# Gated scan with two feed-forward layers: the order of one DMA queue, a second place for raw output weights, and the places of sums and of the first result's read

### What is the reference?

```python
# x, f_logit: [2, 6080, 256]; w_in: [256, 2048]; w_out: [2048, 256] (one pair of each per layer)
f = lower_bound + (1 - lower_bound) * sigmoid(f_logit)
for t in range(6080):
    h = f[:, t] * h + (1 - f[:, t]) * x[:, t];  y[:, t] = h
y = y.reshape(12160, 256)
z = maximum(y @ w_in1, 0) ** 2 @ w_out1
h = z @ w_in2
out = where(h > 0, h, exp(minimum(h, 0)) - 1) @ w_out2
```

### What does the change do?

In phases 0 and 1 SyncE's queue issues, in each step, the load for a coming step first and the store of sums (`keep_sums`) with the raw input weight load later. Layer 1's raw output weights alternate between `w_raw` and a part of `z_raw`. GpSimd's sums of layer 2 go ahead of its part in making inputs, and ScalarE splits sums in place "b" and not "c". The first two residuals of input weights go from GpSimd to VectorE. At the start, the loads of x on ScalarE's queue go ahead of the lower bounds, and the raw weights of pair 1 ahead of x of batch 0. The result of phase 0 is read at place "a" of step 1, not at "c" and "d". Cut to the core:

```diff
@@ -255,6 +254,12 @@
...
             return t.rearrange("p (x m) -> p x m", m=P)
+        def w_slot(layer, p):
+
+            if layer == 1 and p % 2:
+                return z_raw[:, 1, 0].rearrange("p (j d) -> p j d", d=D)
+            return w_raw[:, :, :]
+
         def sums_new(p):
@@ -285,7 +290,7 @@
...
         def wr_count(layer, p):
-            return W_LOADS[1] * (p + 1) if layer == 1 else W_LOADS[1] * PAIRS + W_LOADS[2] * (p + 1)
+            return W_LOADS[1] * (p // 2 + 1) if layer == 1 else W_LOADS[1] * PAIRS // 2 + W_LOADS[2] * (p + 1)
         block = ctx.enter_context(nc.Block())
@@ -320,11 +325,7 @@
             def raw_in_done(layer, p):
-                v = PAIRS * (layer - 1) + p
-                if v < 2:
-                    sp.wait_ge(raw_lo_first, v + 1)
-                else:
-                    sp.wait_ge(raw_lo, v - 1)
+                sp.wait_ge(raw_lo, PAIRS * (layer - 1) + p + 1)
             def load_raw_in(layer, p):
...
@@ -347,15 +348,19 @@
...
                 v = PAIRS * (layer - 1) + p
-                if v >= 1:
-                    sp.wait_ge(w_lo, v)
+                o = w_slot(layer, p)
                 if layer == 1:
-                    sp.dma_start(w_raw[:, :, :], wout1_v[:, 2 * p:2 * p + 2, :]).then_inc(wr_loaded, DMA_INC)
+                    if p == 1:
+                        sp.wait_ge(scanned0, CH * B)
+                    if p >= 2:
+                        sp.wait_ge(w_lo, p - 1)
+                    sp.dma_start(o, wout1_v[:, 2 * p:2 * p + 2, :]).then_inc(wr_loaded[p % 2], DMA_INC)
                     return
+                sp.wait_ge(w_lo, PAIRS - 1 if p == 0 else v)
                 for j in range(2):
                     for c in range(CH):
-                        sp.dma_start(w_raw[:, j, c * P:(c + 1) * P].rearrange("p (a e) -> p a e", e=SQ),
-                                     wout2_v[:, 2 * p + j, :, c, :]).then_inc(wr_loaded, DMA_INC)
+                        sp.dma_start(o[:, j, c * P:(c + 1) * P].rearrange("p (a e) -> p a e", e=SQ),
+                                     wout2_v[:, 2 * p + j, :, c, :]).then_inc(wr_loaded[0], DMA_INC)
             def keep_q(layer, p):
...
@@ -436,42 +441,47 @@
...
                     if known(ph.order, 0):
+                        if p == PAIRS - 1:
+                            load_q(ahead(p + 1))
                         if p >= 1:
+                            if p < PAIRS - 1:
+                                load_raw_out(1, p + 1)
+                            keep_q(1, p)
+                            if 2 <= p < 5:
+                                load_f(1, p - 1)
+                                load_x(1, p - 1)
+                            if p == 6:
+                                load_f(2, 0)
+                                load_x(2, 0)
                             keep_sums(1, p - 1)
...
                                 load_raw_in(2, p + 3 - PAIRS)
-                            load_raw_out(1, p)
-                            keep_q(1, p)
-                        if p >= 2 and p < 5:
-                            load_f(1, p - 1)
-                            load_x(1, p - 1)
-                        if p == 6:
-                            load_f(2, 0)
-                            load_x(2, 0)
-                        if p >= PAIRS - 2:
-                            load_q(nxt)
                         continue
                     if known(ph.order, 1):
+                        if p < PAIRS - 1:
+                            load_q(ahead(p + 1))
+                        else:
+                            load_sums(ahead(p + 1))
+                            load_s(ahead(p + 1))
+                        if p in (1, 4, 6):
+                            load_f(2, (p + 1) // 2)
+                            load_x(2, (p + 1) // 2)
+                        if p >= 1:
+                            keep_w2(p - 1)
+                        load_raw_out(2, p)
+                        keep_q(2, p)
                         if p == 0:
...
                                 load_raw_in(2, p + 1)
-                            keep_w2(p - 1)
-                        load_raw_out(2, p)
-                        if p in (1, 4, 6):
-                            load_f(2, (p + 1) // 2)
-                            load_x(2, (p + 1) // 2)
-                        keep_q(2, p)
-                        if p < PAIRS - 2:
-                            load_q(nxt)
-                        else:
-                            load_sums(nxt)
-                            load_s(nxt)
                         continue
+                    if known(ph.order, 2) and p == 0:
+                        load_sums(ahead(1))
+                        load_s(ahead(1))
                     if known(ph.order, 2) and p == 0:
...
@@ -499,13 +509,14 @@
...
             load_rows(f_logit, 0, 0, S, xa[:, 0].rearrange("p n s -> p (n s)"), f0_loaded[0])
+            load_raw_in(1, 1)
             load_rows(x, 0, 0, S, xb[:, 0].rearrange("p n s -> p (n s)"), x0_loaded[0])
-            load_raw_in(1, 1)
             load_raw_out(1, 0)
...
             keep_q(1, 0)
+            load_raw_out(1, 1)
             load_raw_in(1, 3)
...
@@ -549,10 +560,8 @@
...
                     pe.wait_ge(q_loaded[pr.par()], DMA_INC * (pr.p // 2 + 1))
-                elif pr.p < 2:
-                    pe.wait_ge(raw_lo_first, pr.p + 1)
                 else:
-                    pe.wait_ge(raw_lo, pr.p - 1)
+                    pe.wait_ge(raw_lo, pr.p + 1)
                 if pr.p == 0 and known(pr.phase.order, 1):
...
@@ -775,7 +784,8 @@
...
                     act.wait_ge(scanned0, CH * B)
-                    act.wait_ge(raw_lo, PAIRS - 2)
+                    act.wait_ge(raw_lo, PAIRS)
+                    act.wait_ge(w_lo, PAIRS)
                     act.wait_ge(sums_lo, PAIRS)
...
@@ -805,14 +815,14 @@
...
             def weights_hi_out(layer, p):
-                act.wait_ge(wr_loaded, wr_count(layer, p))
+                act.wait_ge(wr_loaded[p % 2 if layer == 1 else 0], wr_count(layer, p))
                 if layer == 1:
...
                     o = wout2[:, p % 2, :, 0, :]
-                nc.scalar.activation(o, w_raw[:, :, :], ACT.Copy).then_inc(w_hi, 1)
+                nc.scalar.activation(o, w_slot(layer, p), ACT.Copy).then_inc(w_hi, 1)
             def hosted(ph, p, place):
@@ -822,7 +832,7 @@
...
                         quarters_hi(1, p + 1)
-                    if place == "c":
+                    if place == "b":
                         sums_hi_of(1, p)
...
@@ -832,9 +842,9 @@
...
                 before = phase_before(ph)
-                if before.layer == 1 and at == (1, "c"):
+                if before.layer == 1 and at == ((1, "a") if ph.plain() else (1, "c")):
                     keep_z(before, 1)
-                if before.layer == 1 and at == (1, "d"):
+                if before.layer == 1 and at == ((1, "a") if ph.plain() else (1, "d")):
                     keep_z(before, 0)
...
@@ -1009,11 +1019,11 @@
...
             load0(f_logit, 1, xa[:, 1], f0_loaded[1], range(2, G))
+            load0(x, 1, xb[:, 1], x0_loaded[1], range(2, G))
             with nc.allow_non_contiguous_dma(reason="256 values"):
...
                     act.dma_start(lb[:, c:c + 1], lb_v[c]).then_inc(lb_loaded, DMA_INC)
-            load0(x, 1, xb[:, 1], x0_loaded[1], range(2, G))
             act.wait_ge(carried, 1)
...
@@ -1021,8 +1031,8 @@
...
             split0(1, 1)
+            quarters_hi(1, 1)
             gates0(0)
-            quarters_hi(1, 1)
             pr0, pr1 = pair_of(first(0), 0), pair_of(first(0), 1)
...
@@ -1123,7 +1133,7 @@
...
                     dve.wait_ge(sums_lo, 2 * PAIRS)
-                    dve.wait_ge(raw_lo, 2 * PAIRS - 2)
+                    dve.wait_ge(raw_lo, 2 * PAIRS)
                 else:
...
@@ -1139,7 +1149,7 @@
...
                 t = wout1[:, 2 * p:2 * p + 2] if layer == 1 else wout2[:, p % 2]
-                nc.vector.tensor_tensor(t[:, :, 1, :], w_raw[:, :, :], t[:, :, 0, :].bitcast(F32),
+                nc.vector.tensor_tensor(t[:, :, 1, :], w_slot(layer, p), t[:, :, 0, :].bitcast(F32),
                                         ALU.subtract).then_inc(w_lo, 1)
...
@@ -1244,7 +1254,7 @@
...
                 if early(s):
-                    dve.wait_ge(raw_lo, PAIRS - 3)
+                    dve.wait_ge(raw_lo, PAIRS - 1)
                     dve.wait_ge(sums_lo, PAIRS - 1)
...
@@ -1320,17 +1330,19 @@
...
             turn0(1, xa, z_raw, f0_loaded, f0_turned)
-            turn0(1, xb, y_raw, x0_loaded, x0_turned)
             dve.wait_ge(lb_loaded, DMA_INC * CH)
...
             nc.vector.tensor_scalar(mid[:, :], lb[:, :], 0.5, 0.5, ALU.mult, ALU.add).then_inc(consts_done, 1)
+            turn0(1, xb, y_raw, x0_loaded, x0_turned)
             gate0(1, 0)
             scan0(1, 0)
+            quarters_lo(1, 0)
+            lo0(1, 0)
             gate0(1, 1)
-            lo0(1, 0)
             scan0(1, 1)
...
             lo0(1, 1)
```

(12 more changed lines are left out.)

### What did one profiled run look like?

How to read it: one execution, slowest core, us unless ns; L and a number is a source line. 1 busy time by engine, 2 the same in 40 slices (tenths; PEclk the granted TensorE clock), 3 DMA queues, 4 the chain that set the end, 5 groups by cost and what they waited for, 6 DMA issues and landing times. The chain is left out here.

```text
span 2004.0 us, 27895 instructions
## 1 busy us (share of the span) xinstructions
PE 1970.4 (98%) x8714; PEld 1636.8 (82%) x8714; DVE 1580.1 (79%) x1762; ACT 1509.7 (75%) x1810; POOL 616.1 (31%) x507
## 2 busy tenths in 40 slices
PE   6999999999999999999999999999999999999998
PEld 4877788888888888888888888888888888888887
DVE  5736688888888888888888888888888887876887
ACT  5968678778777777777877777777777777767765
POOL 2447223232232332322323223233232232322410
PEclk9999999999999999999999999999999999999999
DMA  5667644445344344444444544434444443443453
GB/s 134 189 189 219 210 139 131 130 139 140 119 143 144 114 155 144 123 138 141 128 129 138 143 124 144 144 114 153 141 128 130 140 126 119 144 132 122 139 168 102
DMA packets 251784, 283.07 MB, mean 141 GB/s; under 512 B 178953, under 2 KB 188169, under 8 KB 251657
## 3 DMA queue, kind: packets, MB, share of 16 engines
q1 hardware_dynamic: 249280, 281.21, 46.3%
q10 hardware_dynamic: 2376, 0.53, 0.1%
HBM read 249.30 MB, written 32.37 MB: 141 GB/s over the span
## 5 line engine op out<-in xcount | busy, mean ns | idle before, releaser
L533 PE MATMUL acc<-hid_hi,wout 128*128 128x512 f32 (+1 forms) x3072 | 1144.9, 388 | 7.9 <-ACT z_raw L783 4.7
L533 PE MATMUL ring<-t_hi,s_w 128*128 128x512 f32 (+1 forms) x2720 | 1038.0, 388 | 19.4 <-DVE t_lo L1317 9.8
L533 PEld LDWEIGHTS acc<-hid_hi,wout 128*128 128x128 f32 x3072 | 577.9, 188 | 123.7 <-issue 8.1
L533 PEld LDWEIGHTS ring<-t_hi,s_w 128*128 128x128 f32 x2720 | 511.8, 188 | 124.1 <-issue 8.1
L533 PE MATMUL acc<-hid_lo,wout 128*128 128x512 f32 (+1 forms) x1536 | 595.7, 388 | 0.0
L533 PE MATMUL ring<-t_lo,s_w 128*128 128x512 f32 (+1 forms) x1360 | 527.6, 388 | 0.0
L1538 POOL TENSOR_TENSOR xb<-xb,m_sb 128x512 f32<-128x512 f32 (+1 forms) x176 | 225.7, 1283 | 971.0 <-DVE hid_lo L1226 965.0
L954 ACT ACTIVATE m_sb<-ring 128x512 f32<-128x512 f32 (+1 forms) x176 | 104.5, 594 | 368.1 <-PE ring L533 355.4
L533 PEld LDWEIGHTS acc<-hid_lo,wout 128*128 128x128 f32 x1536 | 289.1, 188 | 57.0
L533 PEld LDWEIGHTS ring<-t_lo,s_w 128*128 128x128 f32 x1360 | 255.9, 188 | 50.8
L1226 DVE TENSOR_TENSOR hid_lo<-xa,hid_hi 128x1024 fp32r<-128x1024 f32 (+1 forms) x192 | 232.4, 1210 | 79.5 <-ACT hid_hi L933 79.2
(11 more groups left out here) (100 smaller groups left out, 1705.7 us busy)
## 6 DMA issues: line engine op xcount, KB each, us to landing
s_w<-s_kept SPq DMA_DIRECT2D x184, 512.0 KB, 3.8
s_w<-s_kept SPq DMA_DIRECT2D x176, 384.0 KB, 4.1
wout<-w_kept SPq DMA_DIRECT2D x96, 512.0 KB, 4.4
out_dram<-o_sb SPq DMA_DIRECT2D x88, 128.0 KB, 3.5
f_raw<-in_f_logit_dram SPq DMA_DIRECT2D x168, 64.0 KB, 3.5
x_raw<-in_x_dram SPq DMA_DIRECT2D x168, 64.0 KB, 2.7
s_kept<-ee SPq DMA_DIRECT2D x16, 512.0 KB, 3.0
s_kept<-s_w SPq DMA_DIRECT2D x8, 512.0 KB, 5.1
```

Of the source, the lines that this page charges most:

```text
L533: mm = nc.tensor.matmul(out_ap, lhs[a], rhs[b], start=start and t == 0, stop=stop and t == 2)
```

### How long did it take before?

| | |
|---|---|
| median of 3 runs | 2008.35 us (2003.95 to 2009.09) |
| profiled execution | 2005.83 us, span 2004.0 us |
| granted TensorE clock, mean | 0.996 |
| TensorE busy | 1970.4 us (98%) |
| VectorE busy | 1580.1 us (79%) |
| ScalarE busy | 1509.7 us (75%) |
| GpSimd busy | 616.1 us (31%) |
| DMA | 283.07 MB, mean 141 GB/s |

### What was expected?

TensorE, busy 1970.4 of 2004.0 us, was taken as the bound, with only waits in the first 205 us winnable: 4.7 + 2 + 3.5 + 5 = 15.2 us, less about 1, giving 1994 us, range 1988 to 2002.

### What happened to the run time?

New time over old: 0.9904, so faster.

| | before | after |
|---|---|---|
| median of 4 runs | 2007.66 us (2003.95 to 2009.09) | 1988.26 us (1985.5 to 1989.18) |
| profiled execution | 2005.83 us, span 2004.0 | 1988.56 us, span 1986.8 |
| TensorE busy | 1970.4 us | 1966.5 us |
| span less TensorE busy | 33.6 us | 20.3 us |
| granted TensorE clock, mean | 0.996 | 0.996 |

The ratio of the times is 0.9904, with a 95% interval of 0.9887 to 0.9921: 19.4 us less where 14.2 were forecast, 0.3 us inside the low end of the range. In the two profiled executions the span fell by 17.2 us, 13.3 of idle time and 3.9 of busy time, though TensorE does the same 8714 matmuls.

The account below looks back on a forecast made before the run.

Parts of the forecast that it names:

- The first read: Wait of 4.7 us for the first result's read: moved ahead of its step's six activations, all 4.7 us go.
- The third phase's load: Wait of 6.5 us for the third phase's first product: queue place hardly changes, GpSimd's sums come earlier, 5 us won.
- The start: First split inputs and GpSimd residual, 7.7 + 2.7 + 2.1 us: x sooner, residual on VectorE, 3.5 us won.
- Output weights: TensorE's waits for output weights, 2.3 us: a second place and an earlier load win about 2 us.
- The small new wait: A small new TensorE wait, place not given, taken off the sum of gains as about 1 us.
- The rival with two new waits of 7 us: First two phases: ScalarE blocked on the read and reordered queue each open 7 us; near 2016 us, slower given 0.02.

### Why the forecast had the sign and the parts, and a sum that was too small

The time fell from 2007.66 to 1988.26 us (ratio 0.9904), because TensorE, which is busy for 98% of the span, stood still between 45 and 205 us for 2.4 us in place of 13.5, and no longer ran at half clock behind the two long waits of 4.7 and 6.5 us. Two parts carry most of it. The read of the first result moved to the head of its step: putting it back alone took the kernel to 1994.46 us, 6.2 more. GpSimd makes the sums of layer 2 ahead of its share of the inputs, and ScalarE splits them one place sooner: putting these two back took it to 1994.16 us, 5.9 more. With both of them and the queue's order in the second phase put back it took 2001.88 us. The rest, about 4 us, is as much as the new start gave alone: on the kernel before it took 2001.92 us against 2006.33. The sums were not tried alone on the kernel before.

**The first read, counted as 4.7 us: right in mechanism, too small.** The wait went, and in the kernel before it was followed by TensorE at half clock. Behind the 4.67 us of idle time the granted clock was 0.66 over 128 to 133 us, and about 1.4 us more went by. Alone on the kernel before the read took it from 2006.99 to 1999.36 us.

**The third phase's load, counted as 5 of 6.5 us: 5.6 measured as idle time, and 2.2 more behind it.** The forecast said that the load's place in the queue hardly changes and that earlier sums free the queue, and that held. What sets this wait is how far the queue's issue leads TensorE's need, with about 7 us from issue to use in every kernel:

| kernel | load issued (L408/L413) | TensorE ready for it | lead | wait |
|---|---|---|---|---|
| before | 196.05 | 196.99 | 0.9 | 6.5 |
| before, new start alone | 195.17 | 196.75 | 1.6 | 5.8 |
| before, early read alone | 191.79 | 191.86 | 0.1 | 6.8 |
| after | 180.66 | 186.49 | 5.8 | 0.9 |
| after, read put back | 186.67 | 191.72 | 5.0 | 1.8 |
| after, queue's order put back | 181.90 | 184.93 | 3.0 | 3.4 |
| after, sums put back | 186.68 | 187.52 | 0.8 | 6.1 |
| after, all three put back | 193.58 | 193.05 | -0.5 | 7.8 |

(Ready is the start of the product less its wait.) The sums bring 5 us of lead and the order in the second phase about 2.8. The lead was lost at 142.6 to 153.85 us of the kernel before, where the whole queue stood behind the store of one step's sums. GpSimd had those sums behind an input residual that waited 15.0 us for ScalarE. The Trainium skill, DMA: Bandwidth & Descriptors, section Anatomy of one DMA — SWDGE (gpsimd) path, says that DMA engines don't wait on semaphores, and that a wait happens on the issuing sequencer before dispatch. The trace agrees: in those 11.2 us nothing behind the store was issued.

**The step that failed is the sum's unit: it added up waits and left out what a wait costs after it ends.** The forecast was 15.2 us of waits less 1 for a small new one. In the two profiles idle time fell by 13.3 us, close to that. The other 3.9 of 17.2 us are busy time. The half clock behind the waits of 4.7 and 6.5 us, 1.4 and 2.2 us by the spacing of the matmuls, makes 3.6 of it. Against that, the start ran longer at half clock: up to batch 0's last part TensorE is busy for 18.8 us after and 17.4 before, 1.4 more. The last 75 us give 1.2 us less of busy time, which the change didn't make, and small differences the other 0.5. The price behind a wait is not given by its length alone: a wait of 4.7 us was followed by 1.4 us of loss in the kernel before and by 2.9 with the three parts put back, one of 5.8 us, with the new start alone, by 1.5. The waits of 0.9 and 1.5 us that are left are followed by matmuls 0.23 us apart, as was the one of 3.4 us with the queue's order put back. The Trainium skill, TensorE: Matmul & The Clock Gate, section HAM oscillation — how this bites in real kernels, describes this cost for a kernel in which a wait for a DMA is followed by matmuls at the lower of two clocks. The trace agrees, with starts 0.43 us apart at the granted clock 0.50.

**The start, counted as 3.5 us of 12.5: fair in size, for a partly wrong reason.** The forecast had x arrive 1.5 us sooner when it is issued ahead of the lower bounds. It landed 2.9 us sooner (7.7 us against 10.65), but nothing came of it: VectorE turned it at 10.85 us against 10.67, now behind a wait of 3.9 us for the lower bounds. The first product started at 15.75 us, not 17.35, by two other steps. The constants from the lower bounds were ready sooner, so ScalarE's first gate began at 11.04 us and not at 12.13, and its first high part at 14.25 and not at 15.03. And VectorE made the residual right behind it (14.91), ahead of the second gate and not behind it (16.52). The wait of 2.7 us for GpSimd's residual went too. In the profile after, the gain at batch 0's last part was only 1.3 us (29.80 against 31.11), because the matmuls before it ran at half clock until 25.0 us, against 20.3 before. The five other kernels with this start reached that part between 27.95 and 29.56 us, the one other with the old start at 32.89; in the one at 27.95 the clock was full from 19 us on. So the 1.3 is one draw of a start that varies by nearly 2 us.

**Output weights, counted as 2 of 2.3 us: the waits went, the time need not have.** With the three other parts put back both were gone and the time was still that of the start alone, as the load's wait grew from 5.8 to 7.8 us and the loss at half clock behind it from 1.5 to 2.4. In the full change, where the queue leads, the 2 us can pass on to the end, but no run isolates them there.

**The small new wait, counted as 1 us**, is there: 1.5 us in the third phase, before the product at 194.71 us, for a copy out of PSUM that ScalarE makes 0.5 us behind its last share of input work. The rival with two new waits of 7 us had nothing in it: ScalarE, held at the head of a step for the read, was back at 118.80 us for the next product's result, which was then ready.

Still open is the difference of 2.2 us between the fall of the medians (19.4) and that of the profiled spans (17.2). It is within the scatter of the runs, which is 5.1 us before. Of the 17.2 us, 0.8 lie in the last 75 us, which the change doesn't touch: they took 74.8 us in the profile before, 74.0 after, and 73.9 with the early read alone.

### What carries over to other kernels?

When one engine is busy throughout, count each of its waits by its length and, where the trace shows the granted clock lower behind it, by the slow matmuls that follow; a few long waits can be worth more than their own sum. That second price is a range and no constant: here 1.4 to 2.9 us. For a load at a boundary of stages, compute the lead of its issue over its need and look upstream for the one semaphore wait that made the queue late, which may be on an engine that is 31% busy. A wait that is removed ahead of such a load counts only when the load moves with it. And when one load is issued ahead of another, look for who waits for the one that now comes later: here x landed 2.9 us sooner, and VectorE stood 3.9 us for the lower bounds where it had stood 4.1 for x.

### What did the runs show of the hardware?

- Between 100 and 210 us, where TensorE was otherwise busy throughout, each of its waits of 4.7 to 7.8 us was followed by 1.4 to 2.9 us of loss at the lower clock, in every profile that had one, and the length alone did not give the loss. Behind waits of 4.7 us it was 1.4, 2.5 and 2.9 us in three kernels; behind 5.8, 6.5 and 7.8 us it was 1.5, 2.2 and 2.4. The waits of 3.4 us and less there had none.
- At the start, where TensorE ran and stood by turns, a wait of only 1.8 us was followed by matmuls 0.43 us apart, in the kernel with GpSimd's sums put back behind its inputs: the product behind it began at 29.18 us, and the granted clock was 0.66 over 30 to 35 us.
- At the start, the time at which the clock rose differed between kernels with the same start: 25.0 us after, about 19 with the read put back, for products that began at 15.75 and 15.60 us.
- The issue of four small DMAs of raw output weights took SyncE 2.8 us where the queue had room, and 6.2 us at 197.58 in the kernel before, where the DMA engines were busy for all of the stretch from 200 to 205 us.
